# A tuned attention and two-network kernel: the second network's first layer by Strassen's scheme

## The diff under test

The second network is worked in 16 "quads" q: half of the tokens p (768 of them, q // 8) by 256 hidden units. In a quad the first layer's product is a 2 by 2 block product (two halves of the 512 inputs, two halves of the tokens of 384 each, two groups of 128 hidden units), formed from seven products instead of eight. Each product is six matmuls of 384 columns. Sums and differences of the inputs are made once for each half of the tokens, those of the weights once for each quad by GpSimd (`weight_sums`), rounded by ScalarE (`weight_highs`) and split by VectorE (`weight_lows`). VectorE combines the products into the four hidden tiles. The second layer of quad q - 1 (`chunk`, three matmuls of 512 columns) stands among the products of quad q, in four groups of nine matmuls: behind the second, the fourth, the fifth and the sixth product. The first network stays as it was but for the eviction of its output, which now goes to memory unrounded. In the diff `...` marks what is left out.

```diff
@@ constants @@
-    N2 = 2 * N1
+    QUADS = NF // 2 * B
+    PER = NF // 2
+    TH = S // 2
+    D2 = 2 * P
+    UP = 4 * P
+    WI = 14 * P
...
@@ names of products and terms @@
+        TOKENS = [[0, 1, 2, 4, 5, 6], [3, 7, 11, 8, 9, 10]]
+        PRODUCTS = [1, 4, 2, 7, 5, 3, 6]
...
+        X_TERMS = {1: ((0, 0), ALU.add, (1, 1)), 3: ((0, 1), ALU.subtract, (1, 1)), 4: ((0, 0), ALU.subtract, (1, 0)),
+                   6: ((0, 0), ALU.add, (0, 1)), 7: ((1, 0), ALU.add, (1, 1))}
...
+        ACT_X_AT = {21: (0, 4), 22: (0, 2), 36: (0, 5), 38: (0, 1), 39: (0, 7), 40: (0, 3), 41: (0, 6)}
+        DVE_X_AT = {23: (0, 4), 39: (0, 1), 40: (0, 7), 41: (0, 3), 42: (0, 6)}
+        POOL_X_AT = {37: (0, 5), 38: (0, 2)}
+        POOL_WS_AT, ACT_WS_AT = {39: 0, 42: 1}, {42: 0, 44: 1}
+        DVE_WS_AT = {43: (0, 0), 44: (0, 1), 45: (1, 0), 46: (1, 1)}
+        X1_SUMS_IN = {1: (1, 4), 2: (7, 3), 3: (6,)}
+        X1_HIGHS_IN = {2: (2, 5, 1), 3: (4, 7), 4: (3, 6)}
+        X1_LOWS_IN = {3: (1,), 4: (4, 7), 5: (3, 5), 6: (6,), 7: (2,)}
...
@@ SyncE @@
-            for c in range(NF, 2 * NF):
-                wait_output(sp, N1 - NF + c - NF)
-                load_weights(c)
...
+            def load_raw(q):
+
+                if q >= 2:
+                    sp.wait_ge(wi_lo_done, 2 * (q - 1))
+                else:
+                    wait_output(sp, N1 - NF + 3 + q)
+                at = q % PER * D2
+                sp.dma_start(raw[q % 2][:, :, :], w_in_v[1][:, :, at:at + D2]).then_inc(raw_in[q % 2], 16)
+
+            def load_out(q):
+
+                if q >= 2:
+                    wait_chunk(sp, q - 2, 3)
+                else:
+                    wait_output(sp, N1 - NF + 7 + q)
+                at = q % PER * D2
+                sp.dma_start(wo_raw[q % 2][:, :, :], w_out_v[1][at:at + D2, :].rearrange("(f p) m -> p f m", p=P)
+                             ).then_inc(wo_in[q % 2], 16)
+
...
@@ GpSimd @@
+            def weight_sums(q):
+                pool.wait_ge(raw_in[q % 2], 16 * (q // 2 + 1))
+                if q >= 2:
+                    pool.wait_ge(m_done, 7 * (q - 1))
+                else:
+                    wait_output(pool, N1 - NF + (3, 6)[q])
+                land, sums = raw[q % 2], wi_sum[q % 2]
+                pool.tensor_tensor(sums[:, UP:2 * UP].rearrange("p (t f) -> p t f", t=2), land[:, 0:2, :], land[:, 2:4, :],
+                                   ALU.add).then_inc(ws_done, 1)
+                pool.tensor_tensor(sums[:, 2 * UP:3 * UP].rearrange("p (t f) -> p t f", t=4), land[:, :, P:D2],
+                                   land[:, :, 0:P], ALU.subtract).then_inc(ws_done, 1)
+                pool.tensor_tensor(sums[:, 3 * UP:WI].rearrange("p (t f) -> p t f", t=2), land[:, 0:2, 0:P],
+                                   land[:, 2:4, P:D2], ALU.add).then_inc(ws_done, 1)
+
+            def out_low(q):
+                pool.wait_ge(wo_hi_done, q + 1)
+                pool.tensor_tensor(wo_lo[q % 2][:, :, :], wo_raw[q % 2][:, :, :], wo_hi[q % 2][:, :, :].bitcast(F32),
+                                   ALU.subtract).then_inc(wo_lo_done, 1)
+
+            def g2_low(q, gi):
+                pool.wait_ge(g2_hi_done, 4 * q + gi + 1)
+                pool.tensor_tensor(g2_lo[q % 2][:, gi, :], h_sb[gi][:, :], g2_hi[q % 2][:, gi, :].bitcast(F32),
+                                   ALU.subtract).then_inc(g2_lo_done, 1)
+
+            for n in range(3, N1):
                 g_low(n)
-                if n in POOL_SPLIT_AT:
-                    split_weights(POOL_SPLIT_AT[n])
+                if n in POOL_X_AT:
+                    x_low_part(*POOL_X_AT[n])
+                if n in POOL_WS_AT:
+                    weight_sums(POOL_WS_AT[n])
+            for q in range(QUADS):
+                if 2 <= q + 1 < QUADS:
+                    weight_sums(q + 1)
+                g2_low(q, 0)
+                g2_low(q, 1)
+                out_low(q)
+                g2_low(q, 2)
+                for name in X1_SUMS_IN.get(q, ()):
+                    x_sum(name)
+                g2_low(q, 3)
...
@@ ScalarE @@
+            def weight_highs(q):
+                land, high = raw[q % 2], wi_hi[q % 2]
+                act.wait_ge(ws_done, 3 * q + 3)
+                act.activation(high[:, UP:WI], wi_sum[q % 2][:, UP:WI], ACT.Copy).then_inc(wi_hi_done, 1)
+                act.activation(high[:, 0:D2].rearrange("p (t f) -> p t f", t=2), land[:, 0:2, 0:P],
+                               ACT.Copy).then_inc(wi_hi_done, 1)
+                act.activation(high[:, D2:UP].rearrange("p (t f) -> p t f", t=2), land[:, 2:4, P:D2],
+                               ACT.Copy).then_inc(wi_hi_done, 1)
+
+            def out_high(q):
+                act.wait_ge(wo_in[q % 2], 16 * (q // 2 + 1))
+                act.activation(wo_hi[q % 2][:, :, :], wo_raw[q % 2][:, :, :], ACT.Copy).then_inc(wo_hi_done, 1)
...
-            def tile2(n):
-                act.wait_ge(h_done, n + 1)
-                act.wait_ge(g_done, n - 1)
-                act.activation(f_a[n % 2][:, :], h_ps[n % 4][:, :], ACT.Tanh).then_inc(tanh_done, 1)
-                if n in EVICT_AT:
-                    evict(EVICT_AT[n])
-                g_high(n - 1)
+            def keep(q, i):
+
+                act.wait_ge(m_done, 7 * q + (1, 2, 5)[i])
+                if i == 2:
+                    act.wait_ge(c_done, 5 * q + 2)
+                elif q >= 1:
+                    act.wait_ge(c_done, 5 * (q - 1) + 2 - i)
+                act.activation(m_sb[i][:, :], m_y if i == 1 else m_x, ACT.Copy).then_inc(m_copied, 1)
+
+            def tanh(q, gi):
+                act.wait_ge(c_done, 5 * q + READY[gi])
+                if 4 * q + gi >= 2:
+                    act.wait_ge(sub_done, 4 * q + gi - 1)
+                act.activation(t2[gi % 2][:, :], h_sb[gi][:, :], ACT.Tanh).then_inc(tanh_done, 1)
+
+            def g2_high(q, gi):
+                act.wait_ge(sub_done, 4 * q + gi + 1)
+                if q >= 2:
+                    wait_chunk(act, q - 2, gi)
+                act.activation(g2_hi[q % 2][:, gi, :], h_sb[gi][:, :], ACT.Copy).then_inc(g2_hi_done, 1)
...
-            for n in range(3, N2):
-                if n < N1:
-                    tile1(n)
-                else:
-                    tile2(n)
+            for n in range(3, N1):
+                tile1(n)
                 if n == 3:
                     copy_x(LAST_PAIR, 1)
-                for c in ROUND_AT.get(n, ()):
-                    round_weights(c)
-            g_high(N2 - 1)
-            copy_out(NB - 1)
+                if n in ROUND_AT:
+                    round_weights(ROUND_AT[n])
+            for q in range(QUADS):
+                keep(q, 0)
+                keep(q, 1)
+                if q == 0:
+                    g_high(N1 - 1)
+                tanh(q, 0)
+                if q == 0:
+                    x2_raw(2, 0)
+                keep(q, 2)
+                tanh(q, 1)
+                g2_high(q, 0)
+                if q == 0:
+                    x2_raw(2, 2)
+                out_high(q)
+                tanh(q, 2)
+                g2_high(q, 1)
+                if 2 <= q + 1 < QUADS:
+                    weight_highs(q + 1)
+                tanh(q, 3)
+                g2_high(q, 2)
+                g2_high(q, 3)
+                for name in X1_HIGHS_IN.get(q, ()):
+                    x_high(1, name)
+                if q == PER:
+                    for c in (0, 2, 4):
+                        copy_out(0, c)
+            for c in (0, 2, 4):
+                copy_out(1, c)
...
@@ VectorE @@
+            def weight_lows(q, part):
+                land, high, low = raw[q % 2], wi_hi[q % 2], wi_lo[q % 2]
+                if part == 0:
+                    dve.wait_ge(wi_hi_done, 3 * q + 1)
+                    dve.tensor_tensor(low[:, UP:WI], wi_sum[q % 2][:, UP:WI], high[:, UP:WI].bitcast(F32),
+                                      ALU.subtract).then_inc(wi_lo_done, 1)
+                    return
+                dve.wait_ge(wi_hi_done, 3 * q + 3)
+                dve.tensor_tensor(low[:, 0:D2].rearrange("p (t f) -> p t f", t=2), land[:, 0:2, 0:P],
+                                  high[:, 0:D2].bitcast(F32).rearrange("p (t f) -> p t f", t=2), ALU.subtract)
+                dve.tensor_tensor(low[:, D2:UP].rearrange("p (t f) -> p t f", t=2), land[:, 2:4, P:D2],
+                                  high[:, D2:UP].bitcast(F32).rearrange("p (t f) -> p t f", t=2),
+                                  ALU.subtract).then_inc(wi_lo_done, 1)
...
-            def tile2(n):
-                dve.wait_ge(tanh_done, n - N1 + 1)
-                dve.wait_ge(g_lo_done, n - 1)
-                dve.tensor_tensor(f_t[n % 2][:, :], h_ps[n % 4][:, :], f_a[n % 2][:, :],
-                                  ALU.subtract).then_inc(g_done, 1)
-                if n in EVICT_AT:
-                    evict(EVICT_AT[n])
-                if n in DVE_SPLIT_AT:
-                    split_weights(DVE_SPLIT_AT[n])
-
```

(203 more changed lines are left out.)

222 lines of the change are left out of this document (160 added, 62 removed).

## The computation

```python
def _moe_ref(x, w_in, w_out, a, b):
    h = x @ w_in
    ...
    g = P / (Q + 1e-06)          # P cubic in h, Q quadratic in |h|
    return (g @ w_out).astype(np.float32)

def _moe2_ref(x, w_in, w_out):
    h = x @ w_in
    g = h - np.tanh(h)
    return (g @ w_out).astype(np.float32)

def reference(**kwargs):
    attn_out = _attn_ref(**attn_kwargs)
    x = np.ascontiguousarray(attn_out.transpose(0, 2, 1, 3)).reshape(B * S, H * D)
    x = _moe_ref(x=x, **moe_kwargs)
    return _moe2_ref(x=x, **moe2_kwargs)
```

## Baseline

| measure | value |
|---|---|
| median time | 783.95 us |
| span of the profiled execution | 779.8 us |
| TensorE matmul busy | 768.6 us (99%) |
| VectorE busy | 501.3 us (64%) |
| ScalarE busy | 491.1 us (63%) |
| GpSimd busy | 286.7 us (37%) |
| chain that ended last, share of TensorE | 91% |
| of it `y_ps` (output, line 1273) and `h_ps` (hidden, line 1252) | 33% and 32% |

### Its profile

How to read it: one execution, slowest core, us unless ns; L and a number is a source line. 1 busy time by engine, 2 the same in 40 slices (tenths; PEclk the granted TensorE clock), 3 DMA queues, 4 the chain that set the end, 5 groups by cost and what they waited for, 6 DMA issues and landing times.

```text
span 779.8 us, 11316 instructions
## 1 busy us (share of the span) xinstructions
PE 768.6 (99%) x4018; PEld 666.2 (85%) x4018; DVE 501.3 (64%) x778; ACT 491.1 (63%) x940; POOL 286.7 (37%) x315
## 2 busy tenths in 40 slices
PE   7999999999999999999999999999999999999998
PEld 7899999999989888888888888888888888888886
DVE  5898898898887999999887979965111111121111
ACT  5788888888998888887666767775222222222222
POOL 3346556555575532222212222237322212222221
PEclk9999999999999999999999999999999999999999
DMA  7487586676341631000000021143000100010001
GB/s 179 96 194 167 136 198 153 145 175 143 94 116 32 193 98 55 1 1 1 1 1 0 28 82 54 34 130 108 1 1 0 55 1 0 1 55 0 1 1 54
DMA packets 66503, 54.27 MB, mean 70 GB/s; under 512 B 30704, under 2 KB 54800, under 8 KB 66448
## 3 DMA queue, kind: packets, MB, share of 16 engines
q1 hardware_dynamic: 66304, 53.52, 26.6%
q10 hardware_dynamic: 144, 0.03, 0.0%
HBM read 29.40 MB, written 3.19 MB: 42 GB/s over the span
## 4 chain that ended last, share of the span: by engine, by line
PE 91%; DVE 3%; ACT 3%; DMA 1%; issue 1%; POOL 1%; SPq 0%; ACTq 0%; POOLq 0%; DVEq 0%
PE y_ps L1273 33%; PE h_ps L1252 32%; PE s_ps L1170 7%; PE pt_ps L1181 7%; PE pv_ps L1204 7%; PE pr_ps L1132 1%; PE pr_ps L1102 1%; ACT pt_hi L656 1%; PE pr_ps L1101 1%; DVE pt_lo L950 1%; PE pr_ps L1122 1%; ACT probs L649 1%; DMA w_raw<-in_moe_w_out_dram 1%; DMA raw_qk<-in_k_dram 0%; DVE nmax L937 0%
## 5 line engine op out<-in xcount | busy, mean ns | idle before, releaser
L597 POOL TENSOR_TENSOR g_lo<-f_t,g_hi 128x512 fp32r<-128x512 f32 x96 | 125.0, 1303 | 366.8 <-ACT g_hi L734 366.8
L1065 DVE TENSOR_TENSOR f_t<-h_ps,f_a 128x512 f32<-128x512 f32 x48 | 33.2, 691 | 203.4 <-ACT f_a L826 203.4
L1252 PE MATMUL h_ps<-x_lo,w_hi 128*128 128x512 f32 x384 | 149.4, 389 | 0.0
L1252 PE MATMUL h_ps<-x_hi,w_lo 128*128 128x512 f32 x384 | 149.4, 389 | 0.0
L1252 PE MATMUL h_ps<-x_hi,w_hi 128*128 128x512 f32 x384 | 149.4, 389 | 0.0
L734 ACT ACTIVATE g_hi<-f_t 128x512 fp32r<-128x512 f32 x96 | 60.8, 633 | 137.5 <-PE y_ps L1273 120.5
L950 DVE TENSOR_TENSOR pt_lo<-pt_ps,pt_hi 128x384 fp32r<-128x384 f32 x192 | 97.9, 551 | 23.1 <-ACT pt_hi L656 21.7
L656 ACT ACTIVATE pt_hi<-pt_ps 128x384 fp32r<-128x384 f32 x192 | 83.6, 488 | 24.8 <-PE pt_ps L1181 24.5
L937 DVE TENSOR_REDUCE nmax<-s_ps 128x1 f32<-128x768 f32 x96 | 90.5, 943 | 1.9 <-PE s_ps L1170 1.7
L649 ACT ACTIVATE probs<-s_ps,nmax 128x768 f32<-128x768 f32 x96 | 86.9, 905 | 3.5 <-DVE nmax L937 3.5
L1252 PEld LDWEIGHTS h_ps<-x_lo,w_hi 128*128 128x128 f32 x384 | 72.1, 188 | 15.1
(11 more groups left out here) (146 smaller groups left out, 1478.0 us busy)
## 6 DMA issues: line engine op xcount, KB each, us to landing
w_raw<-in_moe_w_in_dram SPq DMA_DIRECT2D x32, 256.0 KB, 3.0
w_raw<-in_moe_w_out_dram SPq DMA_DIRECT2D x32, 256.0 KB, 3.5
ka<-qk_b SPq DMA_DIRECT2D x31, 192.0 KB, 3.7
raw_qk<-in_q_dram SPq DMA_DIRECT2D x16, 192.0 KB, 4.1
raw_qk<-in_k_dram SPq DMA_DIRECT2D x16, 192.0 KB, 4.9
qa<-qk_lo SPq DMA_DIRECT2D x16, 192.0 KB, 3.9
qk_b<-qk_lo SPq DMA_DIRECT2D x16, 192.0 KB, 4.0
raw_v<-in_v_dram SPq DMA_DIRECT2D x16, 192.0 KB, 2.7
```

The lines of the kernel that those rows point to most:

```text
L597: pool.tensor_tensor(g_lo[n % 2][:, :], f_t[n % 2][:, :], g_hi[n % 2][:, :].bitcast(F32), ALU.subtract).then_inc(g_lo_done, 1)
L1065: dve.tensor_tensor(f_t[n % 2][:, :], h_ps[n % 4][:, :], f_a[n % 2][:, :], ALU.subtract).then_inc(g_done, 1)
L1252: last = pe.matmul(h_ps[n % 4][:, :], w[f][:, ws], x[:, cols], start=(kt == 0 and i == 0), stop=(kt == KT - 1 and i == 2))
```

## On the chip

New time over old: 1.1465, so slower.

The kernel after takes 897.23 us (median of four runs, 896.26 to 898.86) against 783.05 us before (four runs, the three known ahead and one more): a ratio of 1.1465, 95% interval 1.1442 to 1.1489. It is 114 us slower; 820 us were predicted, with a range of 803 to 843 us.

The account below looks back on a forecast made before the run. The prediction took TensorE to bound the kernel where the change acts. From 784 us it took 14 for the layer, added 57 for waits and 3 for the first network, and took 10 off: 820 us, range 803 to 843 us.

Parts of the forecast that it names:

- TensorE bounds the stretch: Between 560 and 780 us, where the change acts, TensorE is busy for 216.58 of 220 us at full clock.
- the layer saves 14 us: Second network's first layer: 576 matmuls of 512 columns, 130.8 us, become 672 of 384 columns, 116.3 us.
- TensorE waits ahead of quads 2 to 15, 14 times: Between seventh product and next first product, TensorE idles through VectorE's combination, subtraction and three splits, 4.1 us with handovers.
- GpSimd's sums and ScalarE's rounding fit in a quad: In the second network, this work of GpSimd and ScalarE fits in the 15 us of a quad.
- this costs 57 us, 47 after 10 were taken off: Waits ahead of quads 2 to 15: 4.1 us, 14 times, make 57 us; 10 us are then deducted.
- The reason for taking 10 us off: A VectorE split took only 1.22 us at 302.7 us of the trace, so the 1.59 us mean may be high.
- the clock stays full: TensorE's clock in the quads: a lower one after the gaps, or late rounding, would add 15 to 25 us, outside the sum.
- the first network's last tiles cost 3 us more: VectorE's extra work in the last tiles of the first network costs some 3 us more.
- the case without a gap: Next quad's weights are ready before the seventh product ends: 773 us; faster by over 0.3% was given 6%.

## Review

### Why the prediction was wrong in its size and right in its direction

The main cause of the 114 us is the order of the instructions on VectorE and ScalarE. The parts of the weights that the first product of a quad needs are split behind the last combination of the quad before, which waits for the seventh product, and TensorE has nothing to do between the two products. Of the 114 us, 78 are this wait itself and 30 the half clock that followed it. With only the rounding and the splitting of the weights moved to an earlier place in these two programs, the kernel took 796.9 us instead of 897.2, and the waits for the weights fell from 77.9 to 0.6 us.

Point by point:

- That TensorE bounds the stretch and that an idle microsecond there costs one. Right: before, it was busy for 216.58 of 220 us. With the gaps filled by matmuls whose results nobody read, so that the clock stayed full, a quad took 21.27 us (from 711.60 to 732.87 us of that trace), and 15.71 us where no gap was left: 5.56 us more for a gap that the profile shows as a wait of 5.22 us.
- That the layer saves 14 us, from 576 matmuls at 0.227 us against 672 at 0.173. Right in sign, too large. The pure time of a quad is 15.71 us where the weights and the output weights are both ready early; the same work before is 72 matmuls, three times the 5.44 us that the trace of before has between two tiles, 16.32 us. That is 0.61 us in each of 16 quads, 9.8 us. The starts of matmuls in the quads lie 0.232 us apart for 512 columns (nine in 2.09 us) and up to 0.178 us for 384 instead of 0.227 and 0.173. Why the pace is 2% lower there stays open; behind the last product, with the other engines nearly still, it is 0.227 us again.
- That TensorE waits ahead of quads 2 to 15, 14 times, for the chain combination, subtraction, three splits. Right: 14 waits for the last split, and the chain in this order in the timeline of each gap.
- That GpSimd's sums and ScalarE's rounding fit in a quad. Right as far as time goes (GpSimd was busy for 17.84 of 40 us), but where GpSimd's instructions lie in the quad was left out, and that made the next step fail.
- That this costs 57 us, 47 after 10 were taken off. This is the step that failed first: it was 77.9 us, 5.56 each in the mean instead of 4.1. The chain was priced as if GpSimd were still. The subtraction of 384 columns was taken at 0.55 us and took 1.78, because GpSimd was in its own split of 2.35 us. With that split moved away, the subtraction took 0.55 us, eleven of the gaps 3.98 instead of 5.22 us, the waits fell to 60.6 us and the kernel to 869.0 us. The three splits came to 2.9 us against 2.8, but by luck: the one of 1,280 columns took 1.48 us and not the 1.99 that the mean of 1.59 makes by width, and the first of 256 took 1.21 and not 0.40, beside another subtraction of GpSimd. In the first three gaps the second of 256 took 2.02 us beside GpSimd's input sums. The reason for taking 10 us off, that the mean is too high for a split that runs alone, was right: in the kernel before, twelve of the 21 took 1.21 to 1.27 us. An estimate of the waits with GpSimd still takes from the 77.9 us 14 times 1.23 us for the subtraction and 0.80 us for the split of 256, and three times 1.61 us for the last split. It gives 44.7 us, close to the 47; the other 33 us come from GpSimd's instructions. Of these, a run shows the 17 us of the subtraction alone.
- That the clock stays full, with a lower clock as a thing that might add 15 to 25 us. This is the step that failed next: a lower clock was treated as a risk and left out of the sum. Behind a gap of 5.2 us TensorE ran at half its clock, 0.50, for some 6 us, and over 40 us of quads the mean was 0.83 to 0.88. With the gap filled by matmuls of 384 columns whose results nobody read, and nothing else changed, the clock was 1.00 up to 840 us and the time 867.2 us: the low clock cost 30.0 us, above the 15 to 25 us named.
- That the first network's last tiles cost 3 us more, and that nothing else waits. The first part came near: 3.7 us of new waits lie between 500 and 517 us, though whether VectorE's added work causes them was not separated. The second was too small: another 4.4 us are two waits for the split of the output weights, 2.5 us at 532 us and 1.9 us at 885 us, behind the last quad.

The sum as measured goes step by step. With the weights prepared earlier and GpSimd's split of the output weights moved as well, the kernel takes 780.5 us (10 runs), where the kernel before took 782.1 us in the same rounds: 9.8 us saved and some 8 lost, 5.8 of them in waits. So even with no gap the change is worth 0.2%, and not the 11 us that the prediction gave for the case without a gap. The gap and the waits beside it add 867.2 - 780.5 = 86.7 us (867.2 us is the kernel with its gaps filled), of which 77.9 are the waits for the weights and 4.4 those for the output weights. Most of the other 4.4 us can be what a gap costs beyond the wait shown: by estimate 5.56 - 5.22 = 0.34 us in each of the eleven shorter gaps, 3.7 us. The low clock adds 30.0 us: 897.2 us.

The lengthened subtraction is a case for the Trainium skill, page "SBUF — State Buffer", section "Who interferes with whom": a VectorE instruction with two SBUF inputs and a GpSimd instruction that reads SBUF exclude each other, and the later one waits in full. The trace agrees: the subtraction with two SBUF inputs took 1.78 us against 0.55 and ended 0.41 us after GpSimd's split (742.34 and 741.93 us), while the combination that reads one input from PSUM beside the same split took 0.56 us, unchanged. For the clock, the page "TensorE: Matmul & The Clock Gate", section "Part 1: The HAM clock gate", of the Trainium skill says that throttling is the default and activity releases it; the traces agree with 0.50 behind gaps of 5.2 us and 1.00 where the same gaps were filled with matmuls of 384 columns.

### What to carry to other kernels

When a schedule fuses stages, write down for each wait at the start of a unit where in its engine's program the instruction that releases it stands. If it stands behind something that the end of the unit before releases, it cannot overlap with that unit, however idle that engine is: VectorE was busy for 15.83 of 40 us here, and moving six instructions of each quad on two engines was worth 100 us. Give a recurring gap on TensorE a second term for the clock: in this kernel 78 us of gaps cost 30 us more in half clock, and with eleven of the gaps cut to 3.98 us the clock still fell behind each. And look at what GpSimd does beside each VectorE instruction on the critical chain; a mean from another stage can hide it, as 1.59 us for a split did that took 1.22 us alone.

### What was not expected of the hardware

Filling the same gaps kept the clock up only with wide matmuls: 40 matmuls of 128 columns (4.58 us) left the mean clock at 0.982 and the time at 876.8 us, 30 of 384 columns (5.37 us) brought 0.998 over the span and 867.2 us. TensorE was occupied for most of the gap in both. The two fillings differ in the width of the matmuls and in the rest of the gap that they leave open (up to 2.5 us against 1.7), and which of these made the difference was not separated. VectorE's durations in a profile hold the time in which it is blocked: the subtraction of 384 columns ranges from 0.54 to 2.17 us with the same operands.
